# First attention chunk: the copy of the turned probabilities moves to ScalarE and a bank of its own, the q/k splits move up, and the loads are reordered

### Which function is being tuned?

```python
scores = np.where(masks, scale * (q @ k.T), -1e9)      # window 32; or 32 * 4, every 4th
attn = exp(scores - max) / (sum + 1e-9);  x = attn @ v # B 4, heads 8, seq 576, head_dim 64
h = x @ w_in                                           # 2304 x 512 @ 512 x 2048
x = (h * np.tanh(np.log1p(np.exp(np.minimum(h, 20))))) @ w_out
logits = x @ w_gate; e = argmax(logits)                # 8 experts
out = gate * sigmoid((x @ w_output_gate)[e]) * (np.maximum(x @ w1[e], 0) @ w2[e])
```

### What was edited?

The masks come in three loads, each when it is needed, and the second group's load is issued by ScalarE. The q/k split of group G + 2 stands ahead of the exponentials of group G. Turned probabilities of the first chunk get the bank `acc[2]` and are copied to SBUF by ScalarE instead of VectorE. GpSimd rounds the first three weight pieces itself (`split_early`), beside groups 4 to 6, where ScalarE rounded them beside groups 0 to 2.

```diff
--- before.py
+++ after.py
@@ -152,14 +152,17 @@
         ps_s = ctx.enter_context(nc.psum_tensor("ps_s", [P, 2, 512], F32))
         misc = ctx.enter_context(nc.psum_tensor("misc", [P, 512], F32))
         acc = [ctx.enter_context(nc.psum_tensor(f"acc{i}", [P, 512], F32)) for i in range(3)]
-
-        first_in = sem("first_in")
+        turned = acc[2]
+
+        mask_in = [sem(f"mask_in{i}") for i in range(KINDS)]
+        ident_in = sem("ident_in")
         consts_in = sem("consts_in")
         half_set = sem("half_set")
         zeroed = sem("zeroed")
         padded = sem("padded")
         w_raw = [sem(f"w_raw{i}") for i in range(2 * SET)]
         w_rounded = sem("w_rounded")
+        early_rounded = sem("early_rounded")
         w_mlp_lo = sem("w_mlp_lo")
         qkv_in = [sem(f"qkv_in{i}") for i in range(AHEAD)]
         early_in = [sem(f"early_in{i}") for i in range(NG - AHEAD)]
@@ -280,15 +283,23 @@
                     sp.dma_start(to.rearrange("p (k d) -> p k d", k=2),
                                  w_out_v[:, 2 * (n - SET):2 * (n - SET) + 2, :]).then_inc(w_raw[i], 16)
 
+            def load_mask(m):
+                sp.dma_start(mask_sb[:, m, :], masks[m]).then_inc(mask_in[m], 16)
+
             load_group(0)
-            sp.dma_start(ident[:, :], eye).then_inc(first_in, 16)
-            sp.dma_start(mask_sb[:, :, :], masks.rearrange("m q k -> q m k")).then_inc(first_in, 16)
-            for G in range(1, NG):
+            load_mask(FIRST)
+            load_group(2)
+            load_mask(INNER)
+            sp.dma_start(ident[:, :], eye).then_inc(ident_in, 16)
+            load_group(3)
+            load_w(0)
+            load_group(4)
+            load_w(1)
+            for G in range(5, NG):
                 load_group(G)
-                if G <= W_EARLY:
-                    load_w(G - 1)
-            for i in range(W_EARLY, NG - 1):
+            for i in range(2, NG - 1):
                 load_w(i)
+            load_mask(STRADDLE)
             sp.dma_start(tri_sb[:, :, :], tri.rearrange("m q k -> q m k")).then_inc(consts_in, 16)
             sp.dma_start(smalls[:, :], small).then_inc(consts_in, 16)
             sp.dma_start(gate_sb[:, :, :], gates.rearrange("(k p) e -> p k e", p=P)).then_inc(consts_in, 16)
@@ -362,7 +373,8 @@
                     pe.wait_ge(probsT_copied, G)
                 for h in range(HG):
                     at = T_OFF + h % 2 * QP
-                    mm = pe.transpose(ps_s[:, h // 2, at:at + QP], probs_place(G)[:, h, :], ident[0:QP, 0:QP])
+                    to = turned[:, h * QP:(h + 1) * QP] if G < NG else ps_s[:, h // 2, at:at + QP]
+                    mm = pe.transpose(to, probs_place(G)[:, h, :], ident[0:QP, 0:QP])
                 mm.then_inc(probsT_full, 1)
 
             def values(G, bank):
@@ -467,7 +479,7 @@
 
             scores(0)
             scores(1)
-            pe.wait_ge(first_in, 16 * 2)
+            pe.wait_ge(ident_in, 16)
             for G in range(NG + 1):
                 if G > 0:
                     if G > 2:
@@ -624,6 +636,13 @@
                 if G > 1:
                     act.wait_ge(rsum_done, G - 1)
                 nc.scalar.activation(sums_eps[:, r, :], sums[:, r, :], ACT.Copy, bias=1e-9).then_inc(eps_done, 1)
+
+            def copy_turned(G):
+
+                act.wait_ge(probsT_full, G + 1)
+                if G > 0:
+                    act.wait_ge(values_done, G)
+                nc.scalar.activation(probsT[:, :], turned[:, 0:HG * QP], ACT.Copy).then_inc(probsT_copied, 1)
 
             def gate_q(n):
                 u = u_sb[:, n % RING, :]
@@ -677,16 +696,20 @@
                     if c > 0 and st == LOGITS_AT + 1:
                         soft(c - 1)
 
+            act.dma_start(qkv[:, 1, 0:PACK], pack[P:2 * P, :]).then_inc(qkv_in[1], 16)
             nc.scalar.preload_act_table_set("natural_log_exp_and_others")
             act.wait_ge(half_set, 1)
             split_qk(0)
             split_qk(1)
             for G in range(NG + 1):
+                if G + 2 <= NG:
+                    split_qk(G + 2)
+                if G == NG:
+                    copy_turned(G - 1)
+                    split_qk(NG + 1)
                 probs_of(G)
-                if G + 2 <= NG + 1:
-                    split_qk(G + 2)
-                if G < W_EARLY:
-                    split_mlp(G)
+                if 0 < G < NG:
+                    copy_turned(G - 1)
             for c in range(last):
                 round_(c)
             act.wait_ge(values_done, GROUPS)
@@ -729,6 +752,8 @@
             def mask_scores(G):
                 dve.wait_ge(scores_ready, G + 1)
                 m = mask_of(G)
+                if 2 <= G <= NG:
+                    dve.wait_ge(probsT_full, G - 1)
                 nc.vector.scalar_tensor_tensor(out=probs_place(G).rearrange("q (o j) k -> q o (j k)", o=2),
                                                in0=ps_s[0:QP, :, 0:T_OFF], scalar=SCALE,
                                                in1=mask_sb[:, m:m + 1, :].to_broadcast([QP, 2, HG // 2 * P]),
@@ -888,24 +913,23 @@
             nc.vector.memset(before[:, :, :], 0.0).then_inc(zeroed, 1)
             nc.vector.memset(rows[:, :, D:ROW], 0.0).then_inc(zeroed, 1)
             dve.wait_ge(zeroed, 4)
-            dve.wait_ge(first_in, 16 * 2)
             dve.wait_ge(qk_hi_done, 1)
             nc.vector.tensor_tensor(stage_lo[:, 0, 0:V_OFF], qkv[:, 0, 0:V_OFF], hi_place(0).bitcast(F32), ALU.subtract
                                     ).then_inc(qk_lo_done, 1)
+            dve.wait_ge(mask_in[FIRST], 16)
             mask_scores(0)
+            dve.wait_ge(mask_in[INNER], 16)
             for G in range(NG):
-                if G > 0:
-                    copy_probsT(G - 1)
                 if G + 1 < NG:
                     mask_scores(G + 1)
                 normalise(G)
                 if G > 0:
                     split_x(G - 1, acc[(G - 1) % 2])
-            copy_probsT(NG - 1)
             mask_scores(NG)
             split_x(NG - 1, acc[(NG - 1) % 2])
             normalise(NG)
             dve.wait_ge(consts_in, 16 * 3)
+            dve.wait_ge(mask_in[STRADDLE], 16)
             nc.vector.tensor_copy(ids[:, :], smalls[:, 2 * NT * NE:2 * NT * NE + NT]).then_inc(zeroed, 1)
             dve.wait_ge(zeroed, 5)
             for c in range(NCHUNK):
@@ -1031,7 +1055,16 @@
         def _(pool):
             def subtract_mlp(i):
                 at = slice(W_ORDER[i] * PIECE, (W_ORDER[i] + 1) * PIECE)
-                pool.wait_ge(w_rounded, i + 1)
+                pool.wait_ge(w_rounded, i - W_EARLY + 1)
+                nc.gpsimd.tensor_tensor(w_lo[:, at], w_loaded[:, at], w_hi[:, at].bitcast(F32),
+                                        ALU.subtract).then_inc(w_mlp_lo, 1)
+
+            def split_early(i):
+
+                at = slice(W_ORDER[i] * PIECE, (W_ORDER[i] + 1) * PIECE)
+                pool.wait_ge(w_raw[i], 16)
+                nc.gpsimd.tensor_copy(w_hi[:, at], w_loaded[:, at]).then_inc(early_rounded, 1)
+                pool.wait_ge(early_rounded, i + 1)
                 nc.gpsimd.tensor_tensor(w_lo[:, at], w_loaded[:, at], w_hi[:, at].bitcast(F32),
                                         ALU.subtract).then_inc(w_mlp_lo, 1)
 
@@ -1069,8 +1102,8 @@
             subtract_qk(1)
             for G in range(2, NG + 2):
                 subtract_qk(G)
-                if G - 2 < W_EARLY:
-                    subtract_mlp(G - 2)
+                if 4 <= G < 4 + W_EARLY:
+                    split_early(G - 4)
             for c in range(NCHUNK):
                 round_(c)
             subtract_g(NCHUNK * NF - 1)
```

### What does the profiler show before the change?

The page is one execution under the profiler, slowest core; times in us unless marked ns, Lnnn a source line. Parts: engine busy times, 40 slices in busy tenths (PEclk is TensorE's granted clock), DMA queues, the critical chain, the costliest instruction groups (busy, mean ns, idle before and its releaser), DMA issues.

```text
span 839.1 us, 13702 instructions
## 1 busy us (share of the span) xinstructions
PE 791.8 (94%) x4674; PEld 677.9 (81%) x4675; DVE 518.0 (62%) x1093; ACT 416.0 (50%) x991; POOL 303.0 (36%) x235
## 2 busy tenths in 40 slices
PE   3789999999999999999999999939999999999995
PEld 3578888888888888888898899837888888888883
DVE  4856665567555765576557334366676767767752
ACT  5578876656765676567666554523113223123000
POOL 4358743324332433343323221624325053253100
PEclk9999999999999999999999999959999999999998
DMA  9851111112110211021101200419363635634110
GB/s 321 278 172 41 36 36 36 35 35 74 35 35 24 83 38 36 18 73 36 36 17 40 101 0 1 139 63 334 130 206 102 230 113 189 223 113 163 51 38 25
DMA packets 33460, 78.78 MB, mean 94 GB/s; under 512 B 3744, under 2 KB 4544, under 8 KB 33408
## 3 DMA queue, kind: packets, MB, share of 16 engines
q1 hardware_dynamic: 18064, 36.38, 13.6%
q10 hardware_dynamic: 12224, 31.46, 10.8%
q0 software_dynamic: 3120, 10.26, 3.1%
HBM read 65.71 MB, written 12.37 MB: 93 GB/s over the span
## 4 chain that ended last, share of the span: by engine, by line
PE 88%; ACT 4%; DVE 3%; issue 2%; DMA 1%; POOL 1%; SPq 0%; DVEq 0%; POOLq 0%; ACTq 0%
PE acc L403 23%; PE ps_h L388 23%; PE ps_h L513 14%; PE acc L532 14%; PE ps_s L354 3%; PE acc L521 2%; PE misc L372 2%; PE ps_s L365 2%; PE misc L421 2%; PE misc L502 1%; ACT ps_s L620 1%; PE misc L414 1%; ACT ps_h L620 1%; DMA mask_sb<-in_masks 1%; ACT u_sb L635 1%
## 5 line engine op out<-in xcount | busy, mean ns | idle before, releaser
L1045 POOL TENSOR_TENSOR g_lo<-u_sb,g_hi 128x384 fp32r<-128x384 f32 x96 | 97.0, 1010 | 293.9 <-DVE g_hi L784 293.7
L388 PE MATMUL ps_h<-xT_hi,w_hi 128*128 128x384 f32 x384 | 133.9, 349 | 1.3 <-DVE xT_lo L767 1.3
L388 PE MATMUL ps_h<-xT_lo,w_hi 128*128 128x384 f32 x384 | 130.2, 339 | 0.0
L388 PE MATMUL ps_h<-xT_hi,w_lo 128*128 128x384 f32 x384 | 130.1, 339 | 0.0
L631 ACT ACTIVATE u_sb<-u_sb 128x384 f32<-128x384 f32 x96 | 50.3, 524 | 155.4 <-DVE u_sb L773 155.4
L403 PE MATMUL acc<-w_hi,g_hi 128*128 128x512 f32 x288 | 119.7, 416 | 2.0 <-ACT rows L646 1.1
L403 PE MATMUL acc<-w_lo,g_hi 128*128 128x512 f32 x288 | 113.1, 393 | 0.0
L403 PE MATMUL acc<-w_hi,g_lo 128*128 128x512 f32 x288 | 112.8, 392 | 0.0
L773 DVE TENSOR_SCALAR u_sb<-ps_h 128x384 f32<-128x384 f32 x96 | 53.5, 557 | 93.3 <-PE ps_h L388 93.3
L1083 POOL TENSOR_TENSOR w_lo<-stage,w_hi 128x1024 f32 (+1 forms) x32 | 75.7, 2395 | 34.7 <-ACT w_hi L581 25.0
L581 ACT ACTIVATE w_hi<-stage 128x1024 f32 (+1 forms) x32 | 31.6, 1048 | 109.0 <-issue 91.1
(11 more groups left out here) (166 smaller groups left out, 1638.5 us busy)
## 6 DMA issues: line engine op xcount, KB each, us to landing
stage<-in_w ACTq DMA_DIRECT2D x32, 512.0 KB, 4.9
stage<-in_pack SPq DMA_DIRECT2D x44, 352.0 KB, 2.9
stage_w<-in_w ACTq DMA_DIRECT2D x28, 512.0 KB, 4.1
x_row<-dispatched_x SPq DMA_DIRECT2D x22, 258.0 KB
w_loaded<-in_w_in SPq DMA_DIRECT2D x8, 512.0 KB, 7.5
w_loaded<-in_w_out SPq DMA_DIRECT2D x8, 512.0 KB, 5.0
dispatched_x<-x2T SPq DMA_DIRECT2D x8, 258.0 KB, 5.4
stage_w<-in_w SPq DMA_DIRECT2D x4, 512.0 KB, 6.6
```

Of the source, the lines that this page charges most:

```text
L388: mm = pe.matmul(ps_h[f % 2][:, 0:CHUNK], w[:, o:o + P], x[:, c % 2, k, :], start=(k == 0 and w is w_hi and x is xT_hi), stop=(k == KD - 1 ...
L1045: nc.gpsimd.tensor_tensor(g_lo[:, n % RING, :], u_sb[:, n % RING, :], g_hi[:, n % RING, :].bitcast(F32), ALU.subtract).then_inc(g_lo_done, 1)
```

### How long did it take before?

| what | before |
|---|---|
| times of three runs | 841.03, 841.52, 845.32 us |
| span of the profiled execution | 839.1 us |
| busy over the span: PE, DVE, ACT, POOL | 94%, 62%, 50%, 36% |
| chain that ended last | PE 88%, ACT 4%, DVE 3% |
| granted TensorE clock, 0 to 70 us | 1.00 |
| PE busy, 10 to 40 us | 21.87 of 30 us |
| first L388 matmul (`gemm1`) | 43.97 us |

### What was expected?

The prediction took the first chunk's attention, eight groups in a chain nothing overlaps until about 44 us, then a nearly always busy TensorE, as the bound. Start 2.7, steps 0.8 and end 0.7 sum to 4.2 us: 837.3 us, range 834.5 to 840.5.

### Did it help?

The kernel now needs 0.55% less time.

The changed kernel takes 837.34 us (median of six executions; 836.18 to 839.62), the kernel before 842.06 us (median of six, the three above among them; 841.03 to 845.32): 4.72 us less. The ratio is 0.9945, with a 95% interval of 0.9928 to 0.9961, that is 3.3 to 6.1 us. The profiled execution has a span of 835.3 us against 839.1 us.

What follows compares the result with a forecast made beforehand.

Steps and rivals of the forecast that it cites:

- The start: First chunk's attention up to the second turn: smaller mask load 1.5 us earlier, earlier third split, 0.7 us given back; gain 2.7 us.
- The 0.7 us that its copy was then to lose: First turned copy on ScalarE: queues behind the second group's exponentials, which gives back 0.7 us of the gain.
- The steps: From turn to turn, mean 3.81 us: only waits for late splits vanish, 5 x 0.16 = 0.8 us.
- the unhindered loop of before: One step between the first two turns: turn, copy, values, scores, taking 3.65 us in the kernel before.
- the loop argument: In each step: moving the 0.56 us copy to ScalarE leaves it in the loop, so VectorE's relief doesn't shorten it.
- The end: Seventh turn to first feed-forward matmul, 5.56 us: without masking and copying between, about 4.9 us remain; gain 0.7 us.
- forecast to keep up at 1.2 us a rounding: GpSimd rounding three weight pieces: keeps up at 1.2 us; at 2.35 us, later q and k subtractions up to 3.8 us late.
- The feared slower kernel: GpSimd's queue: rounding at 4 us a piece delays three groups by about 8 us, ending near 845 us; slower by over 0.5%: 0.07.
- Whole to the end: After the first feed-forward matmul TensorE is nearly always busy, so time saved before it, 4.2 us, reaches the end almost whole.

### Why was the prediction right, and where its reasons were not?

The forecast was 837.3 us for a measured 837.34 us, with time saved before the first feed-forward matmul reaching the end almost whole. That the two agree to 0.04 us is luck: the forecast took 4.2 us off the 841.52 us then known, while the measured gain is 4.72 us from 842.06 us, two differences of 0.5 us that cancel, and its interval is 3.3 to 6.1 us. The mechanism held in the main: in the traces the first feed-forward matmul starts 4.72 us sooner.

The main cause is the start of the chain. In the first chunk the attention groups run with little overlap, and the first group's probabilities are turned (transposed by TensorE, below "the first turn") 3.03 us sooner, at 12.54 against 15.57 us. It takes two parts together: with the new loads alone, in the kernel before, the first turn came 1.32 us sooner; with the changed kernel's loads put back it came 0.33 us sooner, with its splits put back 1.26 us; with both parts in the kernel before, 3.01 us. Early data give less than half of the gain while the third group's split stands behind the first exponentials, and an early split without its data holds the exponentials back. Putting the loads back took 2.85 us of the 4.72 us gained before the first feed-forward matmul, putting the splits back all 4.72 us; putting back the copy took 0.89 us, the roundings 1.34 us.

**The start: 2.7 us forecast by the second turn, 3.12 us measured.** Close, for a reason partly wrong. The forecast took the mask load for the obstacle and a smaller mask for the cure (1.5 us). With the old single mask load but the wait for it moved behind the first subtraction, scoring began at 5.37 us (7.14 before) and masking at 6.71 us, waiting for TensorE. The place of the wait was the cost. The new loads even bring the first group's masking later, to 7.21 us in the changed kernel; what they give is the second and third group's q and k, for which ScalarE otherwise idled 3.52 and 2.33 us. The first turn was to end near 12.2 us and ended at 12.54 us. The 0.7 us that its copy was then to lose behind the second group's exponentials was not lost: these ended with the turn, at 12.54 us, and the copy began at 12.68 us.

**The steps: 0.8 us forecast for five of them, 1.24 us measured.** A step is the time from one turn to the next. The forecast held that the copy of the turned probabilities stays in TensorE's loop whoever makes it, that VectorE's relief would not shorten it, and that only the waits for late splits go. With the copy back on VectorE steps were 3.67 us, as in the unhindered loop of before (3.65 us), and 3.59 us in the changed kernel: the loop argument holds, but ScalarE's copy is 0.07 us shorter (0.49 against 0.56 us), a term that was left out. The rest of the shortening from 3.81 us is the splits that no longer come late: in the kernel before, with the new loads and early splits alone, the second to sixth steps were 3.67 us as well.

**The end: 0.7 us forecast, 0.36 us measured.** The forecast counted two copies, two products with v, one turn and one output split between the seventh turn and the first feed-forward matmul, 4.9 us instead of 5.56 us. The path was right and took 5.20 us. The split is the term that was sized too small: the last four groups' splits write strided columns, and this one's two instructions took 0.51 and 0.50 us, the earlier groups' 0.34 and 0.36 us; with these the same pieces add up to 4.9 us.

**GpSimd: forecast to keep up at 1.2 us a rounding.** A rounding took 1.03 us. With it GpSimd has 4.50 us of work beside three groups that are 3.57 us apart, so it does not keep up (at 1.2 us it would be 4.67 us); it still delayed only one step, by 0.2 us, thanks to a head start of 2.70 us that the forecast does not name. With the splits late, and so no head start, the same work set three steps of 4.5 us. The feared slower kernel was thus a matter of the lead, not of the length of the rounding alone. The Trainium skill, "GPSIMD Engine Reference", section 3.1, gives 1.03 cycles an element for short bodies, which the read and write ports bound, and 2.6 for two inputs; for 1,024 elements at the 1.2 GHz of its example that is an estimate of 0.9 and 2.2 us before dispatch. The rows of 1.03 and 2.35 us lie a little above both.

**Whole to the end.** The sum of the three terms was 4.2 us, the measured one 3.12 + 1.24 + 0.36 = 4.72 us. That the timed medians also differ by 4.72 us is no closer a proof than their interval allows. The profiled executions differ by 3.8 us only: TensorE reached full pace sooner within the first product (0.46 us more gained), and then lost 1.60 us to a stretch at a granted clock of 0.50 near 176 us that the profiled execution of the kernel before doesn't have.

Such low stretches come and go between executions of one kernel: the mean granted clock of the changed kernel's six lay between 0.981 and 0.987, that of 50 executions of the kernel before, timed beside the experiments, between 0.979 and 0.987. Over all eight kernels a mean clock 0.002 lower goes with a span some 1.2 us longer. Brought to one mean clock (0.984) by that straight line, an estimate good to some 0.3 us, the changed kernel is 4.5 us shorter than the kernel before, and the others keep the order and nearly the size of their delay at the first feed-forward matmul:

| kernel | first feed-forward matmul, us later than changed | mean span at one clock, us longer than changed |
|---|---|---|
| changed, copy on VectorE | 0.89 | 0.7 |
| changed, rounding on ScalarE | 1.34 | 1.3 |
| before, new loads and early splits | 2.68 | 2.6 |
| changed, old loads | 2.85 | 2.9 |
| before, new loads | 3.39 | 3.7 |
| before | 4.72 | 4.5 |
| changed, late splits | 4.72 | 4.9 |

So time gained before that matmul did reach the end nearly whole.

### What carries over to other kernels?

In a chain with little overlap, look for three things apart: when the data land, where in the engine's order the instruction that uses them stands, and where the wait stands. Early data without early splits, or the reverse, gave 0.3 to 1.3 us at the first turn, both 3.0 us. Moving a copy to another engine does not take it out of the loop if the same two neighbours wait for it; count only the difference of its durations, and what it stood in front of. An engine with more work per step than the step is long does no harm for a few steps if it starts ahead, so count its lead together with its work; and an engine's share of the chain of waits (24% here) is no measure of what moving its work elsewhere gives (1.34 us lost).

### What did the runs show of the hardware?

The clock fell at the same place of the work, behind `gate_logits` of the first chunk (run during the second), in the profiled executions of four kernels: the changed one, the same with the old loads, the same with late splits, and the kernel before with the new loads alone (down to a granted clock of 0.50 somewhere between 174 and 186 us; from `gate_logits` to the next `gemm2` piece but one they took 9.93 to 9.96 us instead of 8.33 us). It did not in the other four (the kernel before, the changed one with the copy on VectorE or the rounding on ScalarE, and the kernel before with new loads and early splits), though the work around it is the same in all eight. With late splits `gate_logits` started at 178.19 us and the clock fell; in the kernel before it started at 178.17 us and the clock did not.

There are other low stretches: all eight show 0.50 for 17 to 20 us from between 541 and 545 us on, where TensorE is idle for much of it, and again in the last microseconds; the one with the rounding on ScalarE has one more from 824 to 828 us. Likewise the pace of the matmuls rose by the tenth of the first twelve of the first feed-forward product in the changed kernel alone. In the other seven all twelve start 0.32 us apart, though in one, the kernel before with the new loads alone, the last of them is already shorter (0.40 against 0.52 us).

The Trainium skill, "TensorE: Matmul & The Clock Gate", part 1, says that the gate's window is not tied to the kernel's start, so that the moment of a change varies between runs of one kernel. These rows fit that, and so do the mean granted clocks of the single executions, 0.981 to 0.987 for the changed kernel alone. So the dip at 176 us need not be an effect of the change; how many of the changed kernel's executions have it there is open, since only one was profiled.

The granted clock also read 1.00 from 0 to 50 us, where the spacing of the matmuls in the changed kernel shows half pace from the first feed-forward matmul up to 42.3 us.
